# Beginning a batch's routing two heads behind it, with a separate buffer for its squares

### Which function is being tuned?

```python
def _attn_ref(q, k, v, f):
    scores = scale * np.matmul(q, k.transpose(0, 1, 3, 2))
    decay = cum[:, :, :, None] - cum[:, :, None, :]      # cum: cumulated log f
    ...
    attn = np.exp(scores - scores.max(-1, keepdims=True))
    attn = attn / (np.sum(attn, axis=-1, keepdims=True) + 1e-09)
    return np.matmul(attn, v)

def _moe_ref(x, expert_emb, tau, w1, w2):                # x: 2304 x 512
    xn = x / (np.linalg.norm(x, axis=-1, keepdims=True) + 1e-06)
    en = expert_emb / (np.linalg.norm(expert_emb, axis=-1, keepdims=True) + 1e-06)
    logits = xn @ en.T / tau
    expert_idx = np.argmax(logits, axis=1)
    probs = np.exp(logits - logits.max(-1, keepdims=True))
    probs /= probs.sum(-1, keepdims=True) + 1e-09
    gate_w = probs[np.arange(N), expert_idx]
    for e in range(E):
        mask = expert_idx == e
        out[mask] = gate_w[mask, None] * (np.maximum(x[mask] @ w1[e], 0.0) @ w2[e])
    return out

def _moe2_ref(x, w_gate, w1, w2): ...                    # logits = x @ w_gate, then the same
```

### What does the change do?

The squares go into a buffer `squares` of their own, with no wait for the store of `o_rows`. They are taken in heads 1 to 3 of the next batch (before: 3 to 5), the ranks in head 2 (3), read and summed in head 3 (4 and 5), the entries made in head 4 (6), the root taken in head 4 (6), the logits scaled and the exponentials taken in head 5 (7), the gate made in head 6 of the same batch (before: head 0 of the one after, or behind the last head). The table writes of a batch go into heads 6 and 7 and heads 0 to 2 of the batch that follows (before: heads 1 to 5 of that one, or behind the last head); of batch 2 three are left behind the last head (before: five). `norms(B - 1)` stands behind these as before.

```diff
--- before.py
+++ after.py
@@ -145,6 +145,7 @@
         ones_d = asb("ones_d", [D, P])
         emb_n = asb("emb_n", [P, 4, E])
         tinit = asb("tinit", [P, E * TOK // P, 4], I32)
+        squares = asb("squares", [P, QT, DM])
 
         attention.close()
 
@@ -480,7 +481,7 @@
                         pe.wait_ge(s_embn, 1)
                     if h > 1:
                         pe.wait_ge(norm_done, h - 1)
-                if h % H == 4 and h > H:
+                if h % H == 3 and h > H:
                     pe.wait_ge(rank_read, h // H)
                 if more:
                     by_query(n, 3)
@@ -517,7 +518,7 @@
                 weighted(h, 3)
                 pe.wait_ge(cleared, QT * (h + 1))
                 weighted(h, 4)
-                if h % H == 3 and h > H:
+                if h % H == 2 and h > H:
                     pe.wait_ge(norm_done, h)
                     g_ranks(h // H - 1)
 
@@ -635,8 +636,8 @@
                 act.wait_ge(pv_done, h + 1)
                 act.copy(o_t[:, 0:S], ps[0:D + 1, OT_AT:OT_AT + S]).then_inc(ot_done, 1)
 
-            def g_square(b, t, width=DM, into=0):
-                sq = act.activation(o_rows[(b + into) % 2][:, t, 0:width], o_rows[b % 2][:, t, 0:width], ACT.Square,
+            def g_square(b, t, width=DM):
+                sq = act.activation(squares[:, t, 0:width], o_rows[b % 2][:, t, 0:width], ACT.Square,
                                     accum_out=ssq[:, b * QT + t:b * QT + t + 1])
                 if t == QT - 1:
                     sq.then_inc(ssq_done, 1)
@@ -672,17 +673,16 @@
                     leading_q(h + 2)
                 exps(h, 3)
                 exps(h, 4)
-                if b > 0 and hh == 3:
+                if b > 0 and hh == 1:
                     act.wait_ge(norm_done, b * H)
-                    act.wait_ge(x1_stored, 64 * b)
                     g_square(b - 1, 0)
                     g_square(b - 1, 1)
-                if b > 0 and hh == 4:
+                if b > 0 and hh == 2:
                     g_square(b - 1, 2)
                     g_square(b - 1, 3)
+                if b > 0 and hh == 3:
+                    g_square(b - 1, 4)
                 if b > 0 and hh == 5:
-                    g_square(b - 1, 4)
-                if b > 0 and hh == 7:
                     route_exp(b, b - 1)
                 if h in SPLIT_AT:
                     split_hi(0, SPLIT_AT.index(h), 1)
@@ -690,10 +690,10 @@
                     row_in(h + 1)
 
             act.wait_ge(norm_done, HEADS - 1)
-            g_square(B - 1, 0, DM - D, 1)
+            g_square(B - 1, 0, DM - D)
             keep_ot(HEADS - 1)
             for t in range(1, QT):
-                g_square(B - 1, t, DM - D, 1)
+                g_square(B - 1, t, DM - D)
             act.wait_ge(norm_done, HEADS)
             act.activation(sq_j[:], o_rows[(B - 1) % 2][:, :, DM - D:DM], ACT.Square).then_inc(sq_last, 1)
             route_exp(B, B - 1)
@@ -1001,20 +1001,19 @@
 
             def routing_step(b, hh):
 
-                if hh == 0 and b > 1:
-                    gate_batch(b - 2)
                 if hh == 1:
                     largest_batch(b - 1)
                 if hh == 2:
                     choose_batch(b - 1)
+                if hh == 3:
+                    read_ranks(b - 1)
+                    place_batch(b - 1)
                 if hh == 4:
-                    read_ranks(b - 1)
+                    enter_batch(b - 1)
                 if hh == 5:
-                    place_batch(b - 1)
+                    scale_batch(b - 1)
                 if hh == 6:
-                    enter_batch(b - 1)
-                if hh == 7:
-                    scale_batch(b - 1)
+                    gate_batch(b - 1)
 
             for h in range(HEADS):
                 b, hh = h // H, h % H
@@ -1046,7 +1045,6 @@
             LAST = (B - 1) * QT
             largest_batch(B - 1)
             choose_batch(B - 1)
-            gate_batch(B - 2)
             dve.wait_ge(ssq_done, B)
             dve.wait_ge(sq_last, 1)
             link(dve.tensor_reduce(ssq_b[:], sq_j[:], AX.X, ALU.add))
@@ -1227,13 +1225,15 @@
                     copy_q(h + 2)
                 clear(h, 3)
                 clear(h, 4)
-                if b > 0 and hh == 6:
+                if b > 0 and hh == 4:
                     norms(b - 1)
-                if b > 1 and 1 <= hh <= QT:
-                    if b == 2:
-                        pool.wait_ge(s_init, 64)
-                    scatter(b - 2, range(hh - 1, hh))
-            scatter(B - 2, range(QT))
+                if b == 1 and hh == 6:
+                    pool.wait_ge(s_init, 64)
+                if b > 0 and hh >= 6:
+                    scatter(b - 1, range(hh - 6, hh - 5))
+                if b > 1 and hh < QT - 2:
+                    scatter(b - 2, range(hh + 2, hh + 3))
+            scatter(B - 2, range(2, QT))
             norms(B - 1)
             scatter(B - 1, range(QT))
             chain = Counter(pool, "pool_chain", pchain[0])
```

### What did one profiled run look like?

One profiled execution on the slowest core, in us unless ns is written; L12 is line 12 of the kernel. 1 busy time (PEld: TensorE's weight loads), 2 busy tenths in 40 slices (PEclk: granted clock), 3 DMA queues, 4 the chain that ended last, 5 costly groups with the idle time before them and its releaser, 6 DMA issues.

```text
span 914.4 us, 16446 instructions
## 1 busy us (share of the span) xinstructions
PE 868.5 (95%) x5092; PEld 716.0 (78%) x5093; DVE 560.6 (61%) x1661; ACT 404.5 (44%) x708; POOL 292.0 (32%) x459
## 2 busy tenths in 40 slices
PE   6999999999994899999999999969999999999996
PEld 5888787777774688888888888867888888888884
DVE  6677788888752377566577776636562263426643
ACT  2555555665650444435256435305552253324542
POOL 7444344544525322232332232222221221222220
PEclk7999999999997999999999999989999999999998
DMA  4334444555500746253445552405553162516100
GB/s 133 94 104 129 126 125 120 174 150 148 148 29 27 272 166 220 68 191 99 147 155 173 176 203 87 159 25 201 190 195 120 47 212 63 204 40 218 47 24 24
DMA packets 59244, 119.64 MB, mean 131 GB/s; under 512 B 11934, under 2 KB 20638, under 8 KB 59204
## 3 DMA queue, kind: packets, MB, share of 16 engines
q1 hardware_dynamic: 49476, 96.90, 33.1%
q0 software_dynamic: 9440, 22.18, 7.4%
q10 hardware_dynamic: 288, 0.07, 0.0%
HBM read 104.14 MB, written 17.99 MB: 134 GB/s over the span
## 4 chain that ended last, share of the span: by engine, by line
PE 84%; DVE 6%; DMA 3%; issue 3%; SPq 1%; POOL 1%; ACT 0%; POOLq 0%; DVEq 0%; ACTq 0%
PE ps L589 27%; PE ps L560 26%; PE ps L420 8%; PE ps L407 7%; PE ps L415 4%; PE ps L378 2%; PE ps L448 2%; PE ps L379 2%; PE ps L391 2%; PE ps L390 2%; PE ps L425 2%; DVE ps L824 1%; DMA k_raw<-in_k 1%; DMA xg<-x,ent_next 1%; DVE kA L796 1%
## 5 line engine op out<-in xcount | busy, mean ns | idle before, releaser
L993 DVE TENSOR_TENSOR wlo<-stage,whi 128x1024 fp32r<-128x1024 f32 x136 | 160.0, 1221 | 31.4 <-ACT whi L656 26.1
L656 ACT CAST whi<-stage 128x1024 fp32r<-128x1024 f32 x136 | 133.7, 1057 | 0.0
L724 ACT ACTIVATE h_s<-ps 128x512 f32<-128x512 f32 x44 | 26.3, 599 | 220.5 <-PE ps L560 213.2
L407 PE MATMUL ps<-probT,v_s 128*65 128x448 f32 (+4 forms) x384 | 103.2, 391 | 1.6 <-POOL probT L1174 1.3
L589 PE MATMUL ps<-whi,hT_hi 128*128 128x512 f32 x352 | 100.3, 407 | 0.0
L589 PE MATMUL ps<-whi,hT_lo 128*128 128x512 f32 x352 | 99.1, 403 | 0.0
L560 PE MATMUL ps<-whi,xT_hi 128*128 128x512 f32 x352 | 95.2, 392 | 3.0 <-DVE xT_lo L1071 3.0
L589 PE MATMUL ps<-wlo,hT_hi 128*128 128x512 f32 x352 | 95.6, 394 | 0.0
L560 PE MATMUL ps<-whi,xT_lo 128*128 128x512 f32 x352 | 95.1, 392 | 0.0
L560 PE MATMUL ps<-wlo,xT_hi 128*128 128x512 f32 x352 | 95.0, 392 | 0.0
L824 DVE CUSTOM_DVE_ANT_0 ps<-ps,maskf 128x576 f32<-128x576 f32 (+4 forms) x160 | 75.6, 510 | 24.6 <-PE ps L379 23.9
(11 more groups left out here) (191 smaller groups left out, 1618.3 us busy)
## 6 DMA issues: line engine op xcount, KB each, us to landing
stage<-in_moe_w SPq DMA_DIRECT2D x128, 512.0 KB, 3.7
q_raw<-in_q SPq DMA_DIRECT2D x64, 144.0 KB, 3.1
k_raw<-in_k SPq DMA_DIRECT2D x64, 144.0 KB
v_s<-in_v SPq DMA_DIRECT2D x32, 162.5 KB, 2.3
x<-o_rows SPq DMA_DIRECT2D x8, 512.0 KB
kB<-cum_hl SPq DMA_DIRECT2D x64, 2.2 KB
table<-entry POOLq DMA_INDIRECT x44, 2.1
table<-tinit SPq DMA_DIRECT2D x2, 288.0 KB
```

Source lines behind the costliest of these rows:

```text
L407: mm = pe.matmul(ps[0:D + 1, OT_AT + lo:OT_AT + hi], v_s[h % 3][:, t, :], probT[:, col:col + hi - lo], start=(t == 0), stop=(t == QT - 1 o ...
L656: act.copy(whi[b][:, c, :], stage[:, c, :]).then_inc(w_hi[c], 1)
L724: act.activation(h_s[:, 0:512], h_ps[0], ACT.Relu).then_inc(h_relu[0], 1)
L993: dve.tensor_tensor(wlo[b][:, c, :], stage[:, c, :], whi[b][:, c, :].bitcast(F32), ALU.subtract).then_inc(w_lo[c], 1)
```

### How long did it take before?

| what | before |
|---|---|
| time, median of 3 runs | 911.62 us (910.39 to 913.48) |
| the profiled execution: its time, its span | 915.94 us, 914.4 us |
| PE busy | 868.5 us (95%), 5092 instructions |
| DVE busy | 560.6 us (61%) |
| ACT busy | 404.5 us (44%) |
| POOL busy | 292.0 us (32%) |
| mean granted TensorE clock | 0.98 of full speed |

### Faster or slower?

The edit hardly moved the run time (-0.43%).

| what | before | after |
|---|---|---|
| time, median of 20 runs each | 913.07 us (910.39 to 917.20) | 909.26 us (906.27 to 913.31) |
| ratio after / before | | 0.9957, 95% interval 0.9946 to 0.9968 |
| the profiled execution: its time, its span | 915.94 us, 914.4 us | 910.64 us, 909.1 us |
| PE busy | 868.5 us | 868.8 us |
| DVE, ACT, POOL busy | 560.6, 404.5, 292.0 us | 559.9, 404.4, 289.7 us |

The change is faster by 0.43%, or 0.0043 x 913.07 = 3.9 us (2.9 to 4.9 by the interval). The first three runs of the kernel before, from which the prediction started, had a median of 911.62; with 17 more it is 913.07.

A forecast was written before the change was run, and what follows sets the result against it. Bound by a tight TensorE-VectorE exchange within the heads and by one chain from last head to first expert tile, where the change acts: 911.6 - 6.35 - 0.7 + 0.4 = 905.0 us, range 902.3 to 907.8.

The forecast's parts named there:

- What bounds the stretch behind the last head: Last head to first expert tile: one chain; batch 2's five GpSimd writes delay the root, VectorE idles 5.56 us before scaling.
- The 6.35 us of the chain: Behind the last head: scaling starts at about 277.25 instead of 283.60; writes, table load and gather follow in step.
- 0.8 us for the gate: Batch 2's gate leaves VectorE ahead of the last sums of squares; 1.25 us in a head, 0.8 taken here.
- The warm-up's extra 0.7 us: Before the first expert's transposes: if the clock stays up, warm-up ends with the gather, winning 1.4 us; half counted.
- The heads: 0.8 us and not 0.4: Heads: same work regrouped, one gate more (1.25), fewer idle moments in heads 3 and 6; +0.4, within -1 to +2.
- The strongest way to the other side: VectorE late in heads 3 and 6 of all batches, extra writes and gates stretching others: 913 us; chance of slower 0.02.

The follow-up runs named there:

- four profiles of the changed tail: Changed kernel twice (0.9957, 0.9955), with only batch 2's five writes behind the last head (0.9968), with rank sums in head 4 (0.9970); no gap filled.
- the changed kernel and its variants: Unfilled: changed kernel twice (0.9957, 0.9955); five writes behind the last head (0.9968); gate and writes behind (1.0016); ranks first (0.9950); rank sums in head 4 (0.9970).
- the kernel before and its variant: Kernel before, three profiles, and that kernel with the last norms' root moved ahead of batch 2's five table writes on GpSimd: ratio 0.9972.
- six with the changed order of all steps: Changed kernel twice (0.9957, 0.9955), with five writes behind the last head (0.9968), gap filled (0.9932), ranks first (0.9950), all gaps filled (0.9940).
- that kernel with its gap filled: Kernel before plus 24 warm-up products between head 31's last product and its transposition back: ratio 0.9985 (0.9969 to 1.0001).

### Why the prediction had the direction right and the gain too large

The forecast was 905.0 us and a gain of 6.6 us; measured were 909.26 us and 3.9 us (2.9 to 4.9). The gain comes from one move. The gate of batch 2 is made within the last batch's heads, so its table writes are done before the last sums of squares are complete, and GpSimd takes the last norms' root at once and not behind 6.2 us of writes (276.19 to 282.35). With that gate and its five writes put back behind the last head, and all else as changed, the kernel took 915.07 us, ratio 1.0016 to the kernel before: nothing of the gain was left. The gate is what counts: with only the five writes put back, the scaling started 9.42 us after the last head's last product, as in the second profile of the changed kernel.

**What bounds the stretch behind the last head: right.** The forecast read from the profile that GpSimd's five writes hold up the root, and the root VectorE's scaling of the logits, which started 14.6 us after the last head's last product. With the changed kernel it started 9.4 to 11.0 us after it. From there on the writes, the table load and the gather followed in step, as forecast: the gather was issued 13.4 to 13.5 us behind the scaling in all four profiles of the changed tail, and in two of three of the kernel before.

**The 6.35 us of the chain: mis-sized; this is the step that failed.** The forecast took VectorE to be ready for the scaling at 278.04, less 0.8 us for the gate that it no longer has to make there, and read that moment off a profile in which TensorE kept its full clock and the ranks came in time (5.8 us after the head's last product). That the ranks, another input of VectorE, could come later than this was put at nothing, without a reason. But batch 3's ranks, which VectorE must read before the scaling, stand in TensorE's queue behind 56 warm-up products. When the root moved out of the way and the clock fell, the ranks became the last to arrive, 7.5 to 9.1 us after the head; VectorE waited 1.91 us for them in the first profile of the changed kernel. Over four profiles with the changed tail the scaling started at 11.02, 9.42, 9.42 and 10.96, mean 10.2, so the term was worth 14.6 - 10.2 = 4.4 us and not 6.35.

**Why the ranks came late: the clock.** In these four profiles TensorE's granted clock was 0.50 (1.2 GHz) soon after the 1.5 us in which it idles between the last head's last product and that head's transposition back; this stretched the transposition from 1.34 to as much as 2.41 us and the warm-up from 3.3 to as much as 5.5 us. The longer transposition makes the root late as well (7.67 us after the head in the first profile, 6.60 with the clock kept up), but the ranks come after it. Two runs show both halves of the cause. With 24 small products put into the idle gap, the clock stayed at 1.00, the ranks came at 5.86 and the scaling at 8.19 us: a gain of 6.4 us, the forecast's figure. Its 0.8 for the gate comes out too: VectorE was ready at 9.03 in the kernel before and at 8.19 here. With the ranks put ahead of the warm-up, the clock still fell, but the ranks came at 6.14 and the scaling at 8.61 us, against 9.42 in the changed kernel with a like transposition. In time, the first took 907.42 us (ratio 0.9932, interval 0.9909 to 0.9955) and the second 908.75 us (0.9950, 0.9931 to 0.9968), against 909.85 us (0.9955, 0.9939 to 0.9972) for a repeat of the changed kernel; the intervals overlap, so the size of the improvement in time is not settled, while the place in the chain is.

**The fall is not the changed kernel's alone.** The kernel before, profiled three times, showed it once; its ranks were then 1.63 us later, and its scaling did not move (14.57 us). The forecast said that the clock might stay up later on, at the second warm-up, and named a gain for it, but did not ask what a fall earlier on would cost once nothing hid it. The Trainium skill, in "TensorE: Matmul & The Clock Gate", section "What's actually happening", says that the gate judges activity on a schedule of its own that does not restart with the kernel. By that rule the same gap can be followed by either clock, as the three profiles of one kernel show here, with a gap of 1.49 us in each. Whether the change makes a fall likelier is open: without filling the clock fell in six of six profiles of the changed kernel and its variants (gap 1.55 to 1.56 us) and in one of four of the kernel before and its variant (1.47 to 1.49 us).

**The warm-up's extra 0.7 us: met in size, by luck.** The forecast saw the second warm-up, the 224 products ahead of the first transposes, end after the gathered rows had landed, by about 1.4 us, and counted half of that as won, should the clock stay up there. The first transposes came 5.1 us earlier on average, 32.4 against 27.3 us after the head (three profiles of the kernel before; the same four with the changed tail), 0.7 more than the scaling's 4.4. But the warm-up ended last in only the first of the three profiles of the kernel before; in the second the transposes came with the gathered rows, 1.76 us sooner, and in the third the warm-up was over 1.3 us before the transposes, which were late because the table load took 1.0 us longer. With the changed tail the warm-up still ended last, by about 0.4 us, in two of four profiles. And the clock did not stay up: it was at half during part of the second warm-up in all four profiles of the changed tail. With the gap filled the transposes waited for the gathered rows, at 25.2.

**The heads: 0.8 us and not 0.4.** From head 1 to head 31 three profiles of the kernel before took 233.51, 233.15 and 232.81 us, and six with the changed order of all steps 233.75 to 234.49, mean 233.97. In batch 2, for one, head 3 took 7.53 to 7.57 us before and 7.87 to 8.22 after, head 4 8.20 and 8.28 to 8.43. The forecast had looked for the cost in heads 3 and 6: head 6 did not grow (8.28 to 8.45 before, 8.45 to 8.46 after), and head 0 of the last batch became 0.26 us shorter (8.46 to 8.20), as it had supposed. That a step's cost depends on the head that it stands in was seen when the rank sums were moved from head 3 to head 4: head 3 gained nothing back, head 4 took 9.30 us, and the heads 1.3 us more. Why head 3 keeps its 0.3 us was not found; with batch 2's gate and writes out of the heads it was still 7.88 us in the last batch.

**The sum.** 5.1 - 0.8 = 4.3 us by the profiles, 3.9 (2.9 to 4.9) by the times. Of the 4.3 us by which the forecast of the time missed, the gain accounts for 2.8, and the level for the other 1.45: three runs of the kernel before gave 911.62, twenty gave 913.07, while single executions spread over 7 us. The strongest way to the other side, VectorE late by 1.3 us in two heads of each batch, did not happen.

### What carries over to other kernels?

When a wait is taken away, ask of every other input of the waiting engine when it arrives, not only when the engine's own work is done: a long wait in a profile hides what ended just before it. A warm-up in front of real work in an in-order queue is as long as the clock makes it; put the work that somebody waits for ahead of it, or keep the engine busy through the short gap before it. And take a single profile's clock for one draw: three profiles of the kernel before showed both cases here.

### What did the runs show of the hardware that was not expected?

A gap of 1.5 us in otherwise full work was followed by TensorE's half clock in seven of ten profiles (six of six at 1.55 to 1.56 us, one of four at 1.47 to 1.49 us), and by 3.25 to 7 us at half, though the engine was at work again; with 24 products of 128 columns in the gap (1.50 us) it stayed at full speed in four of four. The phase of the experts, which no kernel here changed except for 24 warm-up products at its start in two of them, took from 609.7 to 614.9 us from the first transposes to the end; in the longest, the third profile of the kernel before, the clock was at half for about 24 us of it, in the shortest, that kernel with its gap filled, for about 10 us (both counted up to 900 us). The clock does not explain the order in full: the second profile of the kernel before had it at half for about 7 us and took 610.4. That spread alone, 5.2 us, is larger than the change's gain.
